# ScalarE makes the high parts of the second layer's weights from pair 2 on, GpSimd keeps their sums and low parts

## The diff under test

For pairs 2 to 15 of the second layer, the conversion of the seven up-weight blocks (`w_hi`) and of the two down-weight blocks (`wd2_hi`) becomes an activation copy on ScalarE. The `w_hi` copy of pair `f + 1` stands in ScalarE's program behind the first unit of pair `f`, and the `wd2_hi` copy behind its second unit. GpSimd goes on making the sums and the low parts, and waits for ScalarE's copies.

```diff
@@ gpsimd
                 nc.gpsimd.tensor_scalar(wd2_hi[i][:, :, :], wd2_raw[i][:, :, :], 1.0, 1.0,
                                         ALU.mult, ALU.mult).then_inc(wd_hi_ready, 1)
+                split_wd2_lo(d)
+
+            def split_wd2_lo(d):
+                i = d % 2
                 pool.wait_ge(wd_hi_ready, d + 1)
...
             for f in range(2, F2):
-                split_w(F1 + f)
-                split_wd2(D1 + f)
+                sum_w(F1 + f)
+                split_w_lo(F1 + f)
+                split_wd2_lo(D1 + f)
@@ scalar
             def split_w_hi(c):
                 act.wait_ge(w_sums, 4 * c + 4)
-                nc.scalar.activation(w_hi[c][:, :, :, :], w_raw[:, 0:7, :, :], ACT.Copy).then_inc(w_hi_ready, 1)
+                if c >= 2:
+                    act.wait_ge(up_done, up_count(last_unit(c - 2), "M3"))
+                nc.scalar.activation(w_hi[c % 2][:, :, :, :], w_raw[:, 0:7, :, :], ACT.Copy).then_inc(w_hi_ready, 1)
...
+            def split_wd2_hi(d):
+                act.wait_ge(wd_in[d % 2], 16 * (d // 2 + 1))
+                nc.scalar.activation(wd2_hi[d % 2][:, :, :], wd2_raw[d % 2][:, :, :], ACT.Copy).then_inc(wd_hi_ready, 1)
...
-            for q in range(Q1 + 2, NQ):
-                unit2(q)
+            for f in range(1, F2):
+                unit2(Q1 + 2 * f)
+                if f + 1 < F2:
+                    split_w_hi(F1 + f + 1)
+                unit2(Q1 + 2 * f + 1)
+                if f + 1 < F2:
+                    split_wd2_hi(D1 + f + 1)
```

## The program it belongs to

```python
# attention: state = gamma * state + k_t v_t^T;  y_t = scale * q_t state     (2 x 8 heads, 768 steps, 64 wide)
def _moe_ref(x, w_gate, w_val, w_out, rms_g):         # x: 1536 x 512, d_ff 1536
    rms = np.sqrt(np.mean(x * x, axis=-1, keepdims=True) + 1e-06)
    xn = x / rms * rms_g
    g = xn @ w_gate
    silu = g * (1.0 / (1.0 + np.exp(-g)))
    return (silu * (xn @ w_val) @ w_out)

def _moe2_ref(x, domain_probs, w1, w2):               # N 1536, D 512, E 4, F 1024
    p = domain_probs / (domain_probs.sum(-1, keepdims=True) + 1e-09)
    out = np.zeros((N, D))
    for e in range(E):
        h = np.maximum(x @ w1[e], 0.0)
        out += p[:, e:e + 1] * (h @ w2[e])
    return out
```

## Where the time went without the edit

| | |
|---|---|
| time, median of 3 runs | 833.75 us (833.43 to 833.76) |
| profiled execution, span | 831.9 us |
| PE matmul busy | 822.5 us (99%) |
| PE weight load busy | 761.6 us (92%) |
| VectorE busy | 545.4 us (66%) |
| GpSimd busy | 462.2 us (56%) |
| ScalarE busy | 258.0 us (31%) |
| granted TensorE clock | 9 tenths or more in all 40 slices of the span |
| chain that ended last | PE 87%, DVE 7%, issue 2%, DMA 2%, ACT 1% |

### Profiler output for the unedited kernel

How to read it: one execution, slowest core, us unless ns; L and a number is a source line. 1 busy time by engine, 2 the same in 40 slices (tenths; PEclk the granted TensorE clock), 3 DMA queues, 4 the chain that set the end, 5 groups by cost and what they waited for, 6 DMA issues and landing times.

```text
span 831.9 us, 13015 instructions
## 1 busy us (share of the span) xinstructions
PE 822.5 (99%) x4786; PEld 761.6 (92%) x4786; DVE 545.4 (66%) x866; ACT 258.0 (31%) x499; POOL 462.2 (56%) x498
## 2 busy tenths in 40 slices
PE   8999999999999999999999999999999999999998
PEld 8889999999999999899999999999998998998997
DVE  4799878888888959855545545545545545545545
ACT  3586643333333334322222222222222222222221
POOL 3899996959596758834724524524524425425100
PEclk9999999999999999999999999999999999999999
DMA  9802000101010010101110110110110110110003
GB/s 349 321 36 76 26 26 26 52 26 52 26 30 28 21 51 26 51 2 51 51 50 1 51 51 1 51 52 1 52 52 0 51 51 1 52 51 1 25 14 140
DMA packets 12877, 43.17 MB, mean 52 GB/s; under 512 B 1424, under 2 KB 1808, under 8 KB 12816
## 3 DMA queue, kind: packets, MB, share of 16 engines
q1 hardware_dynamic: 12528, 41.69, 14.0%
q10 hardware_dynamic: 288, 0.65, 0.2%
HBM read 39.19 MB, written 3.15 MB: 51 GB/s over the span
## 4 chain that ended last, share of the span: by engine, by line
PE 87%; DVE 7%; issue 2%; DMA 2%; ACT 1%; SPq 1%; DVEq 0%
PE bank L623 29%; PE bank L622 29%; PE bank L621 29%; DMA ring<-qkv 2%; DVE x_all L1092 1%; DVE x_lo L294 1%; DVE x_sum L290 1%; DVE probs L1072 1%; PE bank L550 0%; DVE x_all L1221 0%; DVE wd_raw L1176 0%; DVE h_lo L1170 0%; DVE h_raw L1164 0%; DVE x_all L1063 0%; DVE bank L1085 0%
## 5 line engine op out<-in xcount | busy, mean ns | idle before, releaser
L621 PE MATMUL bank<-x_hi,w_hi 128*128 128x384 f32 x784 | 263.7, 336 | 0.7 <-DVE x_lo L294 0.4
L623 PE MATMUL bank<-x_lo,w_hi 128*128 128x384 f32 x784 | 262.9, 335 | 0.0
L622 PE MATMUL bank<-x_hi,w_lo 128*128 128x384 f32 x784 | 262.7, 335 | 0.0
L1246 DVE SCALAR_TENSOR_TENSOR out_acc<-bank,p_norm,out_acc 128x512 f32<-128x512 f32 (+1 forms) x181 | 135.1, 747 | 127.4 <-PE bank L623 127.1
L621 PEld LDWEIGHTS bank<-x_hi,w_hi 128*128 128x128 f32 x784 | 147.2, 188 | 7.8 <-issue 2.6
L422 POOL TENSOR_TENSOR w_lo<-w_raw,w_hi 128x256 fp32r<-128x256 f32 x196 | 152.3, 812 | 3.0 <-ACT w_hi L766 0.8
L622 PEld LDWEIGHTS bank<-x_hi,w_lo 128*128 128x128 f32 x784 | 147.2, 188 | 5.5
L623 PE MATMUL bank<-wd_lo,h_hi 128*128 128x512 f32 (+1 forms) x386 | 152.0, 394 | 0.0
L622 PE MATMUL bank<-wd_hi,h_lo 128*128 128x512 f32 (+1 forms) x386 | 151.6, 393 | 0.0
L621 PE MATMUL bank<-wd_hi,h_hi 128*128 128x512 f32 (+1 forms) x386 | 149.8, 388 | 0.8 <-DVE out_acc L1242 0.6
L623 PEld LDWEIGHTS bank<-x_lo,w_hi 128*128 128x128 f32 x784 | 147.1, 188 | 0.0
(11 more groups left out here) (86 smaller groups left out, 990.4 us busy)
## 6 DMA issues: line engine op xcount, KB each, us to landing
w_raw<-wu SPq DMA_DIRECT2D x28, 512.0 KB, 4.3
ring<-qkv SPq DMA_DIRECT2D x23, 512.0 KB, 9.0
wd_raw<-wd SPq DMA_DIRECT2D x22, 512.0 KB, 3.5
out<-out_acc SPq DMA_DIRECT2D x11, 256.0 KB, 2.0
ring<-qkv ACTq DMA_DIRECT2D x1, 512.0 KB, 7.5
y_first<-t_y_decay SPq DMA_DIRECT2D x1, 256.0 KB, 8.3
out<-out_acc SPq DMA_DIRECT2D x2, 128.0 KB, 1.8
small_sb<-small ACTq DMA_DIRECT2D x1, 126.0 KB, 5.4
```

The lines of the kernel that those rows point to most:

```text
L621: pe.matmul(dst, s_hi, m_hi, start=first, stop=False, skip_group_check=True)
L622: pe.matmul(dst, s_lo, m_hi, start=False, stop=False, skip_group_check=True)
L623: return pe.matmul(dst, s_hi, m_lo, start=False, stop=last, skip_group_check=True)
L1246: nc.vector.scalar_tensor_tensor(out=to, in0=new, scalar=p, in1=to, op0=ALU.mult, op1=ALU.add).then_inc(posted, 1)
```

## On the chip

The edit hardly moved the run time (+0.24%).

The changed kernel takes 835.5 us (835.14 to 835.78), beside 833.7 us (832.69 to 834.29) for the kernel before in the same rounds: ratio 1.0024, 95% interval 1.0014 to 1.0034. It is slower by 1.8 us.

What follows compares the result with a forecast made beforehand. The prediction took TensorE, busy throughout the second layer, as the bound; GpSimd's saved time gained 0 and every possible delay on the path was 0, so 833.7 us, no change, with a range of 832.9 to 834.6 us.

Steps and rivals of the forecast that it cites:

- TensorE is the bound and moved GpSimd time is worth nothing: Second layer: TensorE busy all 100.00 us of a 100 us window; 1.71 + 1.05 us per pair leaving GpSimd gains 0.
- The up-weight copies fit in ScalarE's gap: ScalarE, between a unit's last relu and the next unit's first copy: 1.69 us fit into 2.73 us idle, adding 0.
- The down weights landed by 620.98; ScalarE copies them near 631.3: Down-weight copy in a second-layer pair: input lands before ScalarE's copy, first tile comes near 650, so delay 0.
- The strongest way to slower: ScalarE late after a unit, inserted copies delay the third product: 0.1 us at each of 28, 836.6 us; slower chance 0.04.

## Review

### Why the prediction of no change was wrong

- **TensorE is the bound and moved GpSimd time is worth nothing: right.** In a 100 us window it was busy for 100.00 us before and after, while GpSimd fell from 44.74 to 34.11 us. No run was measurably faster than the kernel before.
- **The up-weight copies fit in ScalarE's gap: right, with more room than said.** The prediction had "1.69 us fit there with about 1 us over". With these 14 copies alone on ScalarE the kernel took 833.43 us beside 833.26, and making 13 of them twice left it at 833.26 beside 833.41. With three in a row it took 842.42 us. TensorE stops only when the copy of the first product comes later than the third product needs it, some 2.8 us more after the one inserted copy and not 1: two surplus copies take 3.46 us and made the product start 0.62 us late.
- **"The down weights landed by 620.98; ScalarE copies them near 631.3": true for that pair, and false for pair 2. This is the step that failed.** It took one steady pair's 10 us of slack for all 14, and so put the delay by the down-weight copies at 0; it measured 2.26 us at one place. Pairs 0 and 1 are worked off interleaved, so the last down tile of pair 0, which frees the buffer, runs at the end of pair 1's last unit. Pair 2's load leaves at 382.31 us and lands at 386.2, whereas ScalarE comes to its copy at 380.7. It stood 5.56 us, held the copy of the next unit's first product behind it (`m`, due at 383.4, started at 387.2), and TensorE stopped for 2.02 us at the third product, which needs that copy. The Trainium skill, "PSUM — Partial Sum Buffer", section "Engine vs sequencer instructions", calls the queues of ScalarE, VectorE and GpSimd strict FIFO; the trace agrees, since `m`'s source was ready and nothing passed the 5.56 us wait.
- **Main cause, shown:** that single wait in ScalarE's order is the whole loss: 835.5 us beside 833.7, 1.8 us (ratio 1.0024). With pair 2's down copy alone back on GpSimd the kernel took 833.22 us beside 833.26. With it still on ScalarE but one instruction later, behind the `m` copy, 833.13 beside 833.26: the wait for the load remains (1.95 us), and TensorE does not feel it. With only the down copies on ScalarE it took 835.65 us beside 833.26.
- **The strongest way to slower had the wrong shape.** It named the right victim, the copies behind an inserted one and the third product, but as 28 delays of 0.1 us (836.6 us). It was one of 2 us; that the total of this rival came near the measured 835.5 us is luck. The trace of the kernel before had it. There GpSimd got pair 2's down weights at 386.40 us, when the load landed, and ScalarE's free gap ended at 383.75; the steady pair from 599 to 631 us was read, the first one was not:

```profile
386.40 1.05 POOL L467 TENSOR_SCALAR wd_hi<-wd_raw 128x1024 fp32r<-128x1024 f32 x1 [15.30 <-DMA wd_raw<-wd]
```

- **The range** (832.9 to 834.6 us) left out a delay at one place; with the 2.26 us of the stop, the sum would have been 836.0 us.

No version beat the kernel before; the best ones are level with it.

### What to carry to other kernels

An engine that takes over work also takes over its waits. Moving a copy from an engine with nothing urgent behind it to one that feeds the bound engine is safe only where its input is there at its place in the order; put a possible wait behind the copies that are due soonest. Check the first and the last iteration by themselves and not the steady one alone: buffers come free by the order of the work there, and an interleaved start can remove a whole unit of slack.

### What the runs showed of the hardware

- A stop of TensorE costs more than its idle time in the profile, by the same 0.24 us for a short and a longer one. The kernel with three up-weight copies in a row had 13 stops of 0.45 us and lost 9.0 us, 0.69 us each; in the rows of the changed kernel's single stop, the idle 2.02 us became 2.26. Some 0.17 us of it is how the rows count: the matmuls of a down tile start 0.23 us apart and their rows are 0.40 us long, and the idle time counts from a row's end. The other 0.08 us is the first matmul behind the stop, 0.25 us to the next start where 0.17 us is usual.
- After a stop of 4.22 us (pair 2's down-weight copy ahead of the last relu of the unit before) the granted clock was 0.50 (1.2 GHz) for 5.4 us with TensorE busy throughout, and then 1.00 (2.4 GHz) again. After the stops of 2.0 us (the changed kernel) and 2.1 us (the earlier copy, with VectorE's order mended) it stayed at 1.00. So a stop twice as long cost about three times as much: 6.9 us against 1.8 and 2.6. The Trainium skill, "TensorE: Matmul & The Clock Gate", section "What's actually happening", names these two levels and ties them to how busy TensorE has been; the trace agrees on both.
- The clock's answer to a stop was not the same in every execution. Of five executions with only the down copies on ScalarE (stop of 1.8 us in the profiled one), four took 835.59 to 835.73 us, and one 837.14 us with a mean granted clock of 0.998 where the others have 1.0. So did one of five of the kernel with the stop of 2.1 us, 837.8 us at 0.998; and one of four of the kernel with the stop of 4.22 us took only 838.62 us, at 0.998 where the others have 0.995 and 0.996. None of the three was profiled, so where its clock fell is not shown.
- A wait travels through engines that run in order. With pair 2's down-weight copy one step earlier in ScalarE's order, ScalarE's wait for the load reached TensorE through VectorE, which stood 7.12 us at an instruction of no urgency with the emptying of a bank behind it. With the emptying moved ahead the kernel took 835.92 us in place of 840.28.
